# Gate weights partly made inside the convolution, one wide token buffer, and weight loads between the side steps

## The diff under test

The gate weights of three experts are turned and multiplied between blocks of the convolution, two ahead of the counts, two between the counts and the summing of marked columns, and those of the last expert behind that. For this, two sequences share one token buffer `tok` of 256 columns a token (192 numbers, and the last 64 again), so that a column is stored by one DMA; the taps of sequence 1 and staged weights have buffers of their own. The second pass combines 2 columns a tile in 14 tiles, before 4 columns a tile in 7. SyncE's weight loads move from before a section's tiles to between the side steps of its tiles, in the first three passes. The scales are stored in four parts at four steps. The table is written after the marks, and the list of rows to read is signalled ahead of the list to write. Small parts that follow from the new buffers are cut. In the windows below the busy times stand in the order TensorE matmul, TensorE weight load, VectorE, ScalarE, GpSimd.

```diff
@@ -79,14 +79,11 @@
         prods = prod[:, 0:FREE].rearrange("p (n b) -> p n b", b=BLOCK)
-        tok = [sb(f"tok{c}", [P, TP, D]) for c in range(C)]
-
-
-        TAPS = TP * H * K
+        tok = sb("tok", [P, TP, XW])
+
+
         TOKEN_HALVES = (slice(0, TP * H // 2), slice(TP * H // 2, TP * H))
@@ -150,18 +147,23 @@
-        w2_staged = [buf[:, i * FC * D:(i + 1) * FC * D] for buf, n in ((tok1_flat, 2), (x_pad, 4), (tok1_flat, 2)) for i in range(n)]
-        assert 2 * FC * D <= FREE - TAPS and 4 * FC * D <= (PAD + TP) * D and len(w2_staged) == E
+        rows_f, token_f = y[:, 0, 0:P], y[:, 1, 0:2 * TP]
+
...
+        w2_more = sb("w2_more", [P, FC * D])
+        w2_gates = sb("w2_gates", [P, E + 1, FC, E])
+        w2_staged = [*[w2_more[:, :]] * 4, *(x_pad[:, PAD * D + i * FC * D:PAD * D + (i + 1) * FC * D] for i in range(3)), w2_more[:, :]]
+        assert PAD * D + 3 * FC * D <= (PAD + TP) * D and len(w2_staged) == E and NB == 7
...
+        lanes_flat = lanes[:, :, :, :].rearrange("p i t e -> p (i t e)")
+        turned_1 = tuple(lanes_flat[:, i * 512:(i + 1) * 512] for i in range(3))
+        turned_2 = (tok_T[:, 0, :], tok_T[:, 1, :], tok_T_b[:, :, :].rearrange("p a t -> p (a t)"))
+        turned_3 = tuple(stage[:, i * 512:(i + 1) * 512] for i in range(3))
+        w2_slot = (0, 0, 0, 0, 1, 2, 3, 0)
+        w2_turned = [*[turned_1] * GATES_EARLY, turned_2, turned_3, turned_2, turned_3, turned_2]
+        assert 3 * 512 <= 7 * TP * E and 3 * 512 <= TP * H * K
+
@@ -264,7 +273,7 @@
-        COLS = (2, AHEAD, AHEAD)
+        COLS = (2, 2, AHEAD)
         FIRST = (0, 3, 2)
@@ -275,6 +284,8 @@
         LIST = (MARK[0] + MARK_STEPS[0], MARK[1] + 2, MARK[2] + 2)
         STEPS = LIST[2] + 1
+        SHARE_PARTS = 4
+        assert all(LIST[p] - COUNT[p] >= SHARE_PARTS for p in (1, 2)) and TP % SHARE_PARTS == 0
         LEAST = tuple(choices_of * S // T for choices_of in (2, 2, 1))
         assert max(LIST[:2]) + 2 < 2 * S // T and TP % AHEAD == 0
@@ -327,8 +338,7 @@
             rows_of = x_rows[p].rearrange("(q t) d -> q t d", q=P)[:, t0:t1, :]
-            nc.sync.dma_start(rows_of[:, :, 0:D], tok[p % C][:, t0:t1, :]).then_inc(x_stored[p], 16)
-            nc.sync.dma_start(rows_of[:, :, D:XW], tok[p % C][:, t0:t1, P:D]).then_inc(x_stored[p], 16)
+            nc.sync.dma_start(rows_of, tok[:, t0:t1, :]).then_inc(x_stored[p], 16)
@@ -423,42 +432,70 @@
             def store_columns(p, j):
                 q, n = p + 1, COLS[p]
-                sp.wait_ge(columns_done[q], j)
+                sp.wait_ge(columns_whole[q], j)
                 t = bass.ds(first_column(p, j, 1), n)
                 rows_of = x_rows[q].rearrange("(q t) d -> q t d", q=P)[:, t, :]
-                sp.dma_start(rows_of[:, :, 0:D], tok[q % C][:, t, :]).then_inc(x_stored[q], 16)
-                sp.dma_start(rows_of[:, :, D:XW], tok[q % C][:, t, P:D]).then_inc(x_stored[q], 16)
-
-            def side(p, g0, j):
+                sp.dma_start(rows_of[:, :, 0:XW], tok[:, t, :]).then_inc(x_stored[q], 16)
+
+            def side(p, g0, j, in_tile=True):
                 q = p + 1
                 if 1 <= p:
-                    with sp.If(j < TP // AHEAD - 1):
+                    with sp.If(j < TP // COLS[p] - 1):
                         sp.wait_ge(y_ready, g0 + j + 1)
                         sp.wait_ge(y_loaded[p - 1], (j + FIRST[p]) * 32)
-                        load_y(p, nc.s_assert_within(j + 1, 1, TP // AHEAD - 1, skip_runtime_bounds_check_because="j is below the last group"))
+                        load_y(p, nc.s_assert_within(j + 1, 1, TP // COLS[p] - 1, skip_runtime_bounds_check_because="j is below the last group"))
                 with sp.If(j <= LAST[p] + 1):
                     with sp.If(j > FIRST[p]):
                         store_columns(p, j)
                 if 1 <= p:
-                    with sp.If(j == COUNT[p] + 1):
-                        sp.wait_ge(scales_made, q - C + 1)
-                        rows_of = x_rows[q].rearrange("(q t) d -> q t d", q=P)
-                        sp.dma_start(rows_of[:, :, XW:SCALED_W], share_sum[:, :].unsqueeze(2), allow_slow_non_contiguous=True)                            .then_inc(x_stored[q], 16)
+                    with sp.If(j > COUNT[p]):
+                        with sp.If(j <= COUNT[p] + SHARE_PARTS):
+                            if in_tile:
+                                sp.wait_ge(y_ready, g0 + j + 1)
+                            sp.wait_ge(scales_made, q - C + 1)
+                            part = nc.s_assert_within(j - (COUNT[p] + 1), 0, SHARE_PARTS - 1,
+                                                      skip_runtime_bounds_check_because="side work runs at its own steps alone")
+                            t = bass.ds(part * (TP // SHARE_PARTS), TP // SHARE_PARTS)
+                            rows_of = x_rows[q].rearrange("(q t) d -> q t d", q=P)
+                            sp.dma_start(rows_of[:, t, XW:SCALED_W], share_sum[:, t].unsqueeze(2), allow_slow_non_contiguous=True)\
+                                .then_inc(x_stored[q], 16)
+
+            weights_later = sp.alloc_register("weights_later")
+
+            def load_w1_first(s, nxt):
+
+                e = bass.ds(sp.snap(nxt[1]) if not isinstance(nxt[1], int) else nxt[1], 1)
+                sp.wait_ge(w_lo_ready, 3 * (s + 1) + 1)
+                sp.sem_inc(weights_seen, 1)
+                load_w1a(nxt[0], e)
+
+            def load_others(s, nxt):
+
+                e = bass.ds(sp.snap(nxt[1]) if not isinstance(nxt[1], int) else nxt[1], 1)
+                sp.wait_ge(w_lo_ready, 3 * (s + 1) + 2)
+                sp.sem_inc(weights_seen, 1)
+                load_w1b(nxt[0], e)
+                sp.wait_ge(w_lo_ready, 3 * (s + 2))
+                sp.sem_inc(weights_seen, 1)
+                load_w2(nxt[0], e)
             def section(p, g0, e, s, nxt):
-                if nxt is not None:
-                    sp.wait_ge(w_lo_ready, 3 * (s + 1) + 1)
-                    load_w1a(*nxt)
-                    sp.wait_ge(w_lo_ready, 3 * (s + 1) + 2)
-                    load_w1b(*nxt)
-                    sp.wait_ge(w_lo_ready, 3 * (s + 2))
-                    load_w2(*nxt)
-                if p <= C:
-                    b0, b1, _ = tile_bounds(sp, p, e)
-                    with sp.Fori(b0, b1) as j:
-                        side(p, g0, j)
+                if p > C:
+                    if nxt is not None:
+                        load_w1_first(s, nxt)
+                        load_others(s, nxt)
+                    return
+                b0, b1, _ = tile_bounds(sp, p, e)
+                sp.reg_sub(weights_later, b1, 1)
+                sp.reg_alu(weights_later, weights_later, b0 + 2, ALU.min)
+                with sp.Fori(b0, b1) as j:
+                    side(p, g0, j)
+                    with sp.If(j == b0):
+                        load_w1_first(s, nxt)
+                    with sp.If(sp.snap(weights_later) == j):
+                        load_others(s, nxt)
             def experts(p):
@@ -485,26 +522,28 @@
                 sp.dma_start(gate_w_b[layer][0:DR, 0, cols], src[P:D, :]).then_inc(gate_w_loaded, 16)
                 sp.dma_start(gate_w_b[layer][DR:P, 1, cols], src[P:D, :]).then_inc(gate_w_loaded, 16)
             load_noise(0)
-            load_w1a(0, 0)
-            load_w1b(0, 0)
-            load_w2(0, 0)
-            for e in STAGED_FIRST:
+            load_w1a(0, slice(0, 1))
+            load_w1b(0, slice(0, 1))
+            load_w2(0, slice(0, 1))
+            stage_w2(0)
+            for g in range(NB - 1):
+                store_block(0, g)
+                if g % 2 == 0 and g // 2 < 3:
+                    sp.wait_ge(w2_turned_ps, g // 2 + 1)
+                    stage_w2(g // 2 + 1)
+            sp.wait_ge(x_used, 1)
+            for e in range(4, 7):
                 stage_w2(e)
-            for g in range(NB):
-                store_block(0, g)
-                if g == NB - 2:
-                    sp.wait_ge(x_used, 1)
-                    for e in STAGED_NEXT:
-                        stage_w2(e)
-            for e in range(len(STAGED_FIRST) + len(STAGED_NEXT), E):
-                sp.wait_ge(w2_turned_ps, e - 5)
-                stage_w2(e)
+            store_block(0, NB - 1)
+            sp.wait_ge(w_lo_ready, 3)
+            load_w1a(0, slice(1, 2))
+            load_w1b(0, slice(1, 2))
+            load_w2(0, slice(1, 2))
+            sp.wait_ge(w2_turned_ps, 4)
+            stage_w2(7)
+            sp.wait_ge(w2_turned_ps, 7)
             load_chunk(1)
             load_noise(1)
-            sp.wait_ge(w_lo_ready, 3)
-            load_w1a(0, 1)
-            load_w1b(0, 1)
-            load_w2(0, 1)
             for p in range(PASSES):
                 sp.wait_ge(routed, p + 1)
@@ -604,13 +643,16 @@
                     with pool.Else():
                         with pool.If(k + 1 < n):
                             copy_scales(g0 + k + 1)
+                if p == 2:
```

(110 more changed lines are left out.)

101 lines of the change are left out of this document (54 added, 47 removed).

## What the kernel has to compute

```python
w = softmax(weight_gen)                                  # (B, S, 8 heads, 7 taps)
out = np.einsum('bshk,bskhg->bshg', w, x_unf)            # x_unf: the 7 tokens up to s
x = out.reshape(B * S, D)                                # 7168 x 192

logits = x @ w_gate                                      # first mixture
noisy_logits = logits + np.log1p(np.exp(x @ w_noise)) * noise
top2 = np.argpartition(-noisy_logits, 2, axis=1)[:, :2]
top2_w = softmax of the two values
for e in range(8):
    for k in range(2):
        out[mask] += top2_w[mask, k, None] * (np.maximum(x[mask] @ w1[e], 0.0) @ w2[e])

logits = x @ w_gate                                      # second mixture, on out
expert_idx = np.argmax(logits, axis=1)
out[mask] = gate_w[mask, None] * (np.maximum(x[mask] @ w1[e], 0.0) @ w2[e])
```

## Baseline

| | before |
|---|---|
| time, median of 3 runs | 1239.42 us (1235.57 to 1241.5) |
| the profiled execution | 1239.0 us, span 1237.2 us |
| TensorE matmul busy | 1118.4 us (90%) |
| VectorE busy | 794.4 us (64%) |
| ScalarE busy | 534.3 us (43%) |
| GpSimd busy | 529.3 us (43%) |
| DMA | 122260 packets, 143.74 MB, 42282 of them under 512 B |

### Profiler output for the unedited kernel

How to read it: one execution, slowest core, us unless ns; L and a number is a source line. 1 busy time by engine, 2 the same in 40 slices (tenths; PEclk the granted TensorE clock), 3 DMA queues, 4 the chain that set the end, 5 groups by cost and what they waited for, 6 DMA issues and landing times.

```text
span 1237.2 us, 28628 instructions
## 1 busy us (share of the span) xinstructions
PE 1118.4 (90%) x7880; PEld 1070.7 (87%) x7881; DVE 794.4 (64%) x1400; ACT 534.3 (43%) x1057; POOL 529.3 (43%) x659
## 2 busy tenths in 40 slices
PE   3999799999999999998889999998988787999995
PEld 2679699898999999998889999998978787899985
DVE  9995488998588655466565454545657654655652
ACT  2342144354444444455334344445554443455542
POOL 1000155565444445444344454444544443565552
PEclk9985599998999999999899999998999798999998
DMA  9171623423423233367465333235667833454410
GB/s 292 52 178 28 188 65 106 116 73 111 113 81 98 85 88 107 103 193 183 94 132 97 92 93 92 87 102 181 186 180 147 143 96 77 119 157 107 130 53 22
DMA packets 122260, 143.74 MB, mean 116 GB/s; under 512 B 42282, under 2 KB 100461, under 8 KB 121964
## 3 DMA queue, kind: packets, MB, share of 16 engines
q1 hardware_dynamic: 102764, 99.74, 31.1%
q0 software_dynamic: 19456, 43.53, 12.7%
HBM read 111.53 MB, written 35.09 MB: 119 GB/s over the span
## 4 chain that ended last, share of the span: by engine, by line
PE 62%; DMA 11%; DVE 11%; issue 9%; POOL 3%; ACT 1%; DVEq 1%; POOLq 1%; ACTq 0%; SPq 0%
PE ps_y L1722 18%; DMA row<-x_rows,read_now 9%; PE ps_y L1723 8%; PE ps_h L1660 5%; PE ps_h L1661 5%; PE ps_h L1664 5%; PE ps_h L1670 5%; PE ps_h L1667 5%; DVE prod L673 3%; PE ps_x L1649 2%; PE ps_x L1650 2%; PE ps_y L1735 2%; DMA y_rows<-y,write_now 2%; DVE prod L685 1%; POOL row L543 1%
## 5 line engine op out<-in xcount | busy, mean ns | idle before, releaser
L1722 PE MATMUL ps_y<-w_hl,h_hi 128*128 128x400 f32 (+1 forms) x1344 | 423.2, 376 | 14.2 <-DVE h_lo L1020 14.1
L1020 DVE SCALAR_TENSOR_TENSOR h_lo<-ps_h,h_hi 128x512 fp32r<-128x512 f32 x404 | 259.1, 684 | 161.4 <-ACT h_hi L1386 152.1
L1723 PE MATMUL ps_y<-w_hl,h_lo 128*128 128x200 f32 (+1 forms) x1344 | 346.4, 258 | 0.0
L1386 ACT ACTIVATE h_hi<-ps_h 128x512 fp32r<-128x512 f32 x370 | 202.8, 595 | 222.1 <-PE ps_h L1670 216.3
L1722 PEld LDWEIGHTS ps_y<-w_hl,h_hi 128*128 128x128 f32 x1344 | 260.5, 194 | 18.5 <-DVE h_lo L1020 17.9
L543 POOL DMA_INDIRECT row<-x_rows,read_now x202 | 223.9, 1108 | 121.1 <-POOL read_now L539 85.7
L1723 PEld LDWEIGHTS ps_y<-w_hl,h_lo 128*128 128x128 f32 x1344 | 264.3, 197 | 0.0
L1660 PE MATMUL ps_h<-xa_hi,w1a_hi 128*128 128x256 f32 x672 | 194.7, 290 | 4.4 <-issue 2.7
L1664 PE MATMUL ps_h<-xa_lo,w1a_hi 128*128 128x256 f32 x672 | 191.4, 285 | 0.5 <-DVE xa_lo L1002 0.5
L1661 PE MATMUL ps_h<-xa_hi,w1a_lo 128*128 128x256 f32 x672 | 191.4, 285 | 0.0
L1667 PE MATMUL ps_h<-xb_hh,w1b_hl 128*128 128x256 f32 x672 | 190.9, 284 | 0.0
(11 more groups left out here) (237 smaller groups left out, 1663.2 us busy)
## 6 DMA issues: line engine op xcount, KB each, us to landing
w_raw<-in_moe_w_dram SPq DMA_DIRECT2D x32, 768.0 KB, 5.0
w1a_raw<-in_moe_w_dram SPq DMA_DIRECT2D x32, 512.0 KB, 3.6
w1b_raw<-in_moe_w_dram SPq DMA_DIRECT2D x64, 256.0 KB
x_rows<-tok SPq DMA_DIRECT2D x21, 384.0 KB, 5.7
x_pad<-y_rows SPq DMA_DIRECT2D x14, 400.0 KB, 4.0
prod<-y_rows SPq DMA_DIRECT2D x14, 400.0 KB, 5.0
x_pad<-in_x_dram SPq DMA_DIRECT2D x2, 2688.0 KB, 10.1
row<-x_rows,read_now POOLq DMA_INDIRECT x202
```

The source lines that it names most:

```text
L1020: nc.vector.scalar_tensor_tensor(out=h_lo[:, i * GF:(i + 1) * GF, :], in0=ps_h[:, i, :].rearrange("p (f t) -> p f t", f=GF), scalar=0.0, i ...
L1386: act.activation(h_hi[:, i * GF:(i + 1) * GF, :], ps_h[:, i, :].rearrange("p (f t) -> p f t", f=GF), ACT.Relu).then_inc(h_hi_ready, 1)
L1722: nc.tensor.matmul(first, h_hi[:, i, cols], both_w, start=(i == 0), stop=False)
L1723: last = nc.tensor.matmul(second, h_lo[:, i, cols], high_w, start=False, stop=(i == FC - 1))
```

## Timing with the edit

Faster: a run takes 3.4% less time than it did.

| | before | after |
|---|---|---|
| median | 1237.49 us (1229.28 to 1241.5, 4 runs) | 1193.3 us (1191.41 to 1197.44, 4 runs) |
| ratio, 95% interval | | 0.9656 (0.9597 to 0.9715) |
| profiled execution: span | 1237.2 us | 1193.3 us |
| first split of the first tile's rows on VectorE | 149.65 us | 132.18 us |
| first pass | 345.3 us | 344.8 us |

The account below looks back on a forecast made before the run. The prediction took TensorE to bound the passes and a chain alternating between VectorE and TensorE to bound the part ahead of the first tile. It forecast 1239 - 17 (front part) - 10 (passes) = 1212 us, range 1198 to 1227.

Parts of the forecast that it names:

- The front part's sum: Ahead of the first tile: its rows, turned at 147.80 us, come at about 131, 17 us saved.
- The two terms: Front part: about 4 us off VectorE's wait for the counts, 13 us off its wait for marked columns to be summed.
- set the pace of the convolution: Convolution: VectorE sets the pace there, where the change makes three experts' gates.
- the first term: Front part: about 4 us off VectorE's 9.04 us wait for the counts; the third expert's gates cost some 2 us.
- the bound: Passes: TensorE waits 36.2 us, mostly for late rows; 7.7 is the first tile's, so at most 28.5 us to win.
- a third, 10 us: Passes: gain taken from spreading side transfers by later weight loads, halved column groups, one store a token, scales in four parts.
- The mechanism that it named: Passes: the queue issues side transfers in bursts behind waits on weight splits; 900 to 960 us loses 9 us of TensorE.
- The route to a slower kernel: First three passes: late weights hold TensorE 1.4 us in each of 24 sections, 34 us, giving 1246 us; chance of slower 0.03.

## Review

### Why the prediction was wrong

The direction was right and the size was not: 1212 us with a range from 1198 to 1227 was forecast, 1193.3 us was measured. A gain of 27 us was forecast, and it was 44.

The front part's sum was right, in part by luck. It was to bring the first tile 17 us forward, from 147.8 to about 131 us, 4 us at VectorE's wait for the counts and 13 us at its wait for the marked columns to be summed; the tile came at 130.26. The two terms were off in ways that cancelled. VectorE was said to set the pace of the convolution also with three experts' gates in it. It does not: two blocks took 20.44 us in place of 17.37, with TensorE busy all the time, and the convolution ended 5.5 us later. So although the wait for the counts fell from 9.04 to 1.40 us, the counts came 1.2 us later than before, and the first term gave nothing. The stretch from the counts to the last sum shrank from 35.5 to 16.8 us, 18.7 us in place of 13, since the wait of 16.60 us went altogether. TensorE ran the same 604 matmuls of the front part in 106.1 us in place of 116.3, at a granted clock of 0.86 in place of 0.82, which the forecast did not count.

The step that failed is the bound and the size of the gain in the passes: "at most 28.5 us are there to win", of which a third, 10 us, was taken. The mechanism that it named, side transfers issued in bursts behind waits on weight splits, was there. The second and third pass gave 26.6 us in the traces. The bound counted one symptom, TensorE's wait for gathered rows, and in the second pass that wait was 2.6 us in all, while the pass gave 14.2. Over all passes it fell from 28.5 to 13.2 us, by half and not by a third. The same bursts also came with result scatters that landed late. VectorE then waited for them before it could overwrite the results (20.3 us before, 4.2 after), and through it TensorE waited for its second operand (14.1 us before, 4.1 after, in full tiles; 9.1 of the 14.1 stand right behind a wait for a scatter). Both TensorE waits together, without the first tile's, were 42.6 us (36.2 - 7.7 + 14.1) and fell to 17.4 (13.7 - 0.4 + 4.1). A second term stood at nothing: 7.4 of the 26.6 us are not idle time but TensorE's busy time for the same matmuls, at a granted clock of 0.98 and 0.92 in the two passes before and 0.99 and 0.95 after.

The 44 us are thus 17.5 us of the front part, where gates were moved from TensorE's path after the convolution into it, and 26.6 us of the second and third pass. The main cause of the gain in the passes is the order of the weight loads in SyncE's program. Before, they stood ahead of an expert's tiles and waited for weight splits, so that side transfers fell behind and went out in bursts, in one place three tiles' stores within 5 us at a DMA share of 0.96. With the loads moved between the side steps and nothing else of the change, the kernel before ran 15.0 us faster than on the same chip without that (ratio 0.9879, 0.9841 to 0.9917), and VectorE's wait for scatters fell to 4.8 us. (Both this kernel and those below raise each loaded tile bound to at least 0, which by itself gave a ratio of 0.9985.) The size is less sure than the sign: against the kernel before on a faster chip, 1227.3 us, it is 6.0 us. The three other parts of the change in the passes (2 columns a tile in the second pass, one store a column, scales in four parts), undone together while the weight loads stayed where the change puts them, cost 0.5 us by medians (some 6 us by the ratios to the kernel before on their chips, 0.9724 and 0.9672, whose intervals overlap). With the weight loads put back as well they cost 15.4 us, and the weight loads put back alone 5.7, without any change in the wait for scatters (6.7 us against 6.5). So the parts do not add up but largely stand in for each other. The forecast spread its 10 us over all four and did not see that one of them alone can be worth as much as all.

The route to a slower kernel, weights arriving after ScalarE wants them, did not show: the first pass, where loads are issued later as well, kept its 345 us.

The starting point had a part too. The kernel before varies from chip to chip (medians of 1225.9 to 1236.3 us on four chips), the kernel after hardly (1193.3 us, and 1193.5 and 1195.8 with its tile bounds raised to at least 0). The forecast began at 1239, the high end, and read the losses of one such execution. In another execution, at 1223.5 us, TensorE's wait for its second operand was 6.1 us and not 14.1, and VectorE's for scatters 14.0 and not 20.3. Against the chips with 1226 to 1229 us the gain is some 34 us, front 18 and passes 15.

What stays open: how many of the passes' 26.6 us the scatters, the rows and the clock each carry by themselves, why the parts combine in just this way, since single differences of 2 to 5 us are within the spread of these runs, and how the front part would fare with two experts in the convolution, which was not tried.

### What to carry to other kernels

When one queue issues both prefetches that wait for a late event and small transfers that are due every tile, put the prefetches behind the small ones; here that order alone was worth 15 us on one chip, and putting the loads back ahead in the kernel after cost 5.7 us (10.4 with range checks on the tile bounds). When bounding what less DMA contention can give, add up every wait that ends in a DMA, those of the engines that reuse a buffer too, and not only the one of the busiest engine, and compare the busiest engine's busy time and granted clock as well. Work moved into another engine's idle time is free only up to that idle time: 1.55 us in two blocks were spare, and TensorE's busy time in them grew by 4.6 us.

### What the runs showed of the hardware

Range checks on register values are not free. With one on each loaded tile bound TensorE's waits put down to issue were 17.1 us in total instead of 2.3, and the kernel took 1204 us; with a maximum with 0 in its place it took 1193.5 us, with no measurable cost. The kernel before spread over 1222.95 to 1238.91 us in 13 runs on one chip, and its waits for late scatters differed from one profile to the next (20.3 us, and 14.0 with the maximum with 0 added), so one trace of it is a sample of these collisions and not their price.
